# A retention, expert and gating chain on one core: scaled key rows made by TensorE and ScalarE from the turned keys, values on ScalarE's DMA queue, early weight splits moved around the routing

**Profile.** One profiled execution on the slowest core, in us unless ns is written; L12 is line 12 of the kernel. 1 busy time (PEld: TensorE's weight loads), 2 busy tenths in 40 slices (PEclk: granted clock), 3 DMA queues, 4 the chain that ended last, 5 costly groups with the idle time before them and its releaser, 6 DMA issues.

```text
span 709.5 us, 13917 instructions
## 1 busy us (share of the span) xinstructions
PE 640.6 (90%) x4899; PEld 558.0 (79%) x4900; DVE 278.6 (39%) x508; ACT 196.5 (28%) x398; POOL 377.0 (53%) x215
## 2 busy tenths in 40 slices
PE   5767868679699499999999999999999999999997
PEld 4767767568488388888888888878898998998996
DVE  4445645784032123243232232324646057037031
ACT  0322222431232022212222122224444244234212
POOL 3534222648476999999999996889402002000000
PEclk7698989858899799999999999999999999999999
DMA  9998996555864444444444454342202102200102
GB/s 207 211 215 199 209 211 193 160 162 150 282 209 120 137 130 141 139 136 144 137 142 136 134 149 129 97 119 90 61 1 75 60 1 60 75 1 0 61 1 75
DMA packets 59498, 87.94 MB, mean 124 GB/s; under 512 B 5197, under 2 KB 33169, under 8 KB 59345
## 3 DMA queue, kind: packets, MB, share of 16 engines
q1 hardware_dynamic: 41313, 63.73, 33.8%
q10 hardware_dynamic: 14704, 12.34, 5.6%
q0 software_dynamic: 3440, 11.27, 5.5%
HBM read 71.32 MB, written 17.84 MB: 126 GB/s over the span
## 4 chain that ended last, share of the span: by engine, by line
PE 73%; issue 8%; DVE 5%; POOL 5%; DMA 5%; SPq 2%; ACT 1%; POOLq 0%; DVEq 0%; ACTq 0%
PE ps L933 26%; PE ps L923 21%; DMA xg<-x_rows,slot_token 3%; PE ps L819 3%; PE ps L850 3%; PE ps L835 3%; PE ps L970 2%; PE ps L788 2%; PE ps L930 2%; PE ps L921 2%; PE ps L924 2%; PE ps L934 2%; DMA eye_k<-in_k_n 2%; POOL xg L661 2%; PE ps L1111 1%
## 5 line engine op out<-in xcount | busy, mean ns | idle before, releaser
L684 POOL TENSOR_TENSOR w_lo<-stage,w_hi 128x1024 f32 x48 | 114.9, 2393 | 8.0 <-POOL w_hi L682 8.0
L682 POOL TENSOR_TENSOR w_hi<-stage,zero 128x1024 f32 x48 | 92.4, 1925 | 5.7 <-PE ps L934 5.7
L923 PE MATMUL ps<-w_lo,w_hi 128*128 128x288 f32 (+1 forms) x252 | 86.0, 341 | 0.0
L1545 DVE TENSOR_TENSOR xt_lo<-ps,xt_hi 128x512 fp32r<-128x512 f32 x25 | 17.3, 692 | 145.9 <-ACT xt_hi L1221 145.9
L933 PE MATMUL ps<-w_lo,xt_hi 128*128 x184 | 74.3, 404 | 0.0
L624 POOL TENSOR_TENSOR eye_k<-eye_k,consts_sb 64x1024 f32<-64x1024 f32 (+2 forms) x18 | 38.2, 2151 | 65.3 <-DMA eye_k<-in_k_n 65.3
L933 PE MATMUL ps<-w_lo,ht_hi 128*128 x184 | 72.8, 396 | 0.0
L923 PE MATMUL ps<-w_hi,w_lo 128*128 128x288 f32 (+1 forms) x189 | 64.6, 342 | 0.0
L923 PE MATMUL ps<-w_hi 128*128 128x288 f32 (+1 forms) x189 | 64.6, 342 | 0.0
L933 PE MATMUL ps<-w_hi,ht_hi 128*128 x161 | 63.7, 396 | 0.0
L933 PE MATMUL ps<-w_hi,ht_lo 128*128 x161 | 63.6, 395 | 0.0
(11 more groups left out here) (206 smaller groups left out, 1458.3 us busy)
## 6 DMA issues: line engine op xcount, KB each, us to landing
stage<-in_w SPq DMA_DIRECT2D x64, 512.0 KB, 3.6
y_slots<-y_sb ACTq DMA_DIRECT2D x24, 256.0 KB
x_rows<-x_sb ACTq DMA_DIRECT2D x8, 576.0 KB, 9.2
out<-out_sb SPq DMA_DIRECT2D x16, 256.0 KB, 2.0
k_pad<-in_k_t SPq DMA_DIRECT2D x14, 288.0 KB, 5.0
q_probs<-in_q_t SPq DMA_DIRECT2D x14, 288.0 KB, 6.2
state_v<-in_v_n SPq DMA_DIRECT2D x14, 288.0 KB, 7.8
eye_k<-in_k_n SPq DMA_DIRECT2D x14, 256.0 KB, 9.4
```

Of the source, the lines that this page charges most:

```text
L682: nc.gpsimd.tensor_tensor(hi, stage[:, j % HP, :], zero[:, 0:1].broadcast_to([P, PIECE]), ALU.add).then_inc(hi_done, 1)
L684: nc.gpsimd.tensor_tensor(lo, stage[:, j % HP, :], hi.bitcast(F32), ALU.subtract).then_inc(split_done, 1)
L923: nc.tensor.matmul(to, *p, start=False, stop=False)
```

**Timings so far.**

| | before |
|---|---|
| three executions | 706.47, 709.71, 711.23 us |
| profiled execution, its own time | 711.25 us |
| span of its profile | 709.5 us |
| granted TensorE clock, mean | 0.942 |
| busy: PE, DVE, ACT, POOL | 640.6, 278.6, 196.5, 377.0 us |
| DMA moved | 87.94 MB, mean 124 GB/s |

**Reference program.**

```python
ret = scale * (q @ k.T) * where(rel >= 0, gamma ** rel, 0)      # 8 heads of 64
x = (ret @ v) as (4, 576, 512)
logits = x @ w_gate;  stay = sigmoid(x @ w_local) >= 0.5          # 8 experts
e = previous e if stay and s > 0 else argmax(logits)
y = softmax(logits)[e] * (relu(x @ w1[e]) @ w2[e])               # 512 -> 1024 -> 512
h = relu(y @ w_in);  u, v = halves(h)
out = (u * (w_spatial @ layernorm(v) + b_spatial)) @ w_out
```

**Patch.** Each chunk's key rows now come from the transposed keys in `k_pad`, by four products with the identity (`turn_keys`), which ScalarE copies out with the decay as its scale (`scale_keys`). `k_n` is not read any more, and the scaled keys have two buffers instead of three. The decay constants are stored once instead of three times (`inside`, `q_decay`) or 128 times (`k_decay`). The values are loaded by ScalarE's queue, two banks of PSUM serve the turned keys and one (before: three) the turned rows. All of expert 0's pieces are loaded in the last three duos; GpSimd splits its first four, high and low, within attention, and the other four low parts among the first gathers, with the high ones on ScalarE ahead of its exponentials. Expert 1's last four pieces are split, high and low, by GpSimd, after gather 6 and before gather 7. The additions of the logits go from VectorE to GpSimd, but for the last. The index `U % 3` of the turned rows goes, and each unit waits for the copy of the one before.

```diff
+    add_const("k_decay", kd_np)
+    add_const("inside", inside_np)
...
-    add_const("q_decay", np.tile(qd_np, (1, 1, GRP)))
+    add_const("q_decay", qd_np)
...
-    eye_k = place("eye_k", [P, 3, 2, NC - 1, 2, DH], F32)
...
-        state_ps = ps[:, 4, 0:2 * DH]
-        turn_ps = ps[:, 5:8, 0:2 * (P + G)]
+        keys_ps = ps[:, 4:6, 0:2 * WIDE]
+        state_ps = ps[:, 6, 0:2 * DH]
+        turn_ps = ps[:, 7, 0:2 * (P + G)]
...
+            def load_k(n, cols, here):
+                for ab in range(2):
+                    sp.dma_start(k_pad[0:DH, n % 2, ab, :, cols], by_width(k_t, n, ab)[:, :, cols]).then_inc(here, 16)
+            def load_q(n, cols, here):
+                for ab in range(2):
+                    sp.dma_start(q_probs[0:DH, n % 3, ab, :, cols], by_width(q_t, n, ab)[:, :, cols]).then_inc(here, 16)
+            load_k(0, slice(0, WIDE), k_first)
+            load_q(0, slice(0, WIDE), q_first)
...
             for n in range(1, DUOS):
...
                 if n >= 2:
+                    sp.wait_ge(keys_turned, (NC - 1) * (n - 1))
...
-                for ab in range(2):
-                    sp.dma_start(k_pad[0:DH, u, ab, :, :], by_width(k_t, n, ab)).then_inc(k_here[u], 16)
+                load_k(n, slice(0, S), k_here[n % 2])
...
-                if n >= 3:
-                    sp.wait_ge(state_sum, (NC - 1) * (n - 2))
-                for ab in range(2):
-                    sp.dma_start(k_rows(r, ab), by_token(k_n, n, ab)[:, 0:NC - 1, :]).then_inc(kn_here[r], 16)
-                if n >= 2:
-                    sp.wait_ge(out_ready, NC * (n - 1))
-                for ab in range(2):
-                    sp.dma_start(v_rows(u, ab), by_token(v_n, n, ab)).then_inc(v_here[u], 16)
+                load_q(n, slice(0, S), q_here[n % 3])
...
-            for m in range(EARLY - HP):
+                if n >= DUOS - 3:
+                    for m in range(2 * (n - DUOS + 3), 2 * (n - DUOS + 4) if n < DUOS - 1 else NP_E):
+                        weights_in(m)
+            sp.dma_start(b_rows[:, :], b_spatial.rearrange("(a s) -> a s", a=1).broadcast_to([P, S])).then_inc(bias_in, 16)
+            for m in range(NP_E, EARLY - HP):
                 weights_in(m)
-            sp.dma_start(b_rows[:, :], b_spatial.rearrange("(a s) -> a s", a=1).broadcast_to([P, S])).then_inc(bias_in, 16)
             sp.wait_ge(lists_ready, 1)
...
-            def scale_k(n, ab, chunks):
...
-                rows = eye_k[DH:P, r, ab, chunks, :, :].rearrange("p c h e -> p c (h e)")
-                shape = list(rows.shape)
-                nc.gpsimd.tensor_tensor(rows, rows, k_decay_c[DH:P, hp:hp + 1, :].broadcast_to(shape), ALU.mult).then_inc(k_scaled, 1)
...
+            def weights_lo(m):
+                hi = early_piece(w_hi, m)
+                pool.wait_ge(hi_early, m - HP + 1)
+                nc.gpsimd.tensor_tensor(early_piece(w_lo, m), stage[:, m % HP, :], hi.bitcast(F32), ALU.subtract).then_inc(split_done, 1)
+            def weights_both(m, nth):
+                hi = early_piece(w_hi, m)
+                pool.wait_ge(stage_in[m % HP], 16 * (m // HP + 1))
+                nc.gpsimd.tensor_tensor(hi, stage[:, m % HP, :], zero[:, 0:1].broadcast_to([P, PIECE]), ALU.add).then_inc(hi_done, 1)
+                pool.wait_ge(hi_done, nth)
+                nc.gpsimd.tensor_tensor(early_piece(w_lo, m), stage[:, m % HP, :], hi.bitcast(F32), ALU.subtract).then_inc(split_done, 1)
...
-            for n in range(1, DUOS):
...
-                for ab in range(2):
-                    scale_k(n, ab, slice(0, NC - 1))
...
-            for m in range(NP_E):
-                weights_lo(m)
+            pool.wait_ge(zero_ready, 1)
+            for n in range(DUOS - 1):
+                add_logits(n)
+                if n >= DUOS - 1 - HP:
+                    m = n - (DUOS - 1 - HP)
+                    weights_both(m, m + 1)
+            def gather(t):
+                nc.gpsimd.indirect_dma_start(xg[:, t, :], None, x_rows, bass.IndirectOffsetOnAxis(ap=slot_token[:, t:t + 1], axis=0)).then_inc(x_gather[t % 4], 16)
+            def gathered(t):
+                pool.wait_ge(x_gather[t % 4], 16 * (t // 4 + 1))
+                pool.sem_inc(x_gathered, 1)
...
-            AHEAD = 3
-            for t in range(TILES + AHEAD):
-                if t < TILES:
-                    nc.gpsimd.indirect_dma_start(xg[:, t, :], None, x_rows, bass.IndirectOffsetOnAxis(ap=slot_token[:, t:t + 1], axis=0)).then_inc(x_gather[t % 4], 16)
-                if t >= AHEAD:
-                    pool.wait_ge(x_gather[(t - AHEAD) % 4], 16 * ((t - AHEAD) // 4 + 1))
-                    pool.sem_inc(x_gathered, 1)
-                if 5 <= t < 5 + 2 * NP_E and t % 2:
-                    weights_lo(NP_E + (t - 5) // 2)
+            gather(0)
+            gather(1)
+            gather(2)
+            weights_lo(HP)
+            gathered(0)
+            gathered(1)
+            gather(3)
+            weights_lo(HP + 1)
+            gathered(2)
+            weights_lo(HP + 2)
+            gather(4)
+            gathered(3)
+            weights_lo(HP + 3)
+            gather(5)
+            gathered(4)
+            for m in range(NP_E, NP_E + HP):
+                weights_lo(m)
+            gather(6)
+            gathered(5)
+            for m in range(NP_E + HP, 2 * NP_E):
+                weights_both(m, m - 2 * HP + 1)
+            for t in range(7, TILES):
+                gather(t)
+                gathered(t - 1)
+            gathered(TILES - 1)
+            pool.sem_inc(hi_done, EARLY - 2 * HP)
...
+            def turn_keys(n, c):
+                u, G_ = n % 2, NG * n + c // GRP
+                at, t = c % GRP * CH, slice(c * CH, (c + 1) * CH)
+                if n == 0 and c == 0:
+                    pe.wait_ge(ident_in, 16)
+                if c % GRP == 0 and G_ >= 2:
+                    pe.wait_ge(keys_scaled, 2 * (G_ - 1))
+                for ab in range(2):
+                    for h in range(2):
+                        mm = nc.tensor.matmul(keys_ps[columns(h), G_ % 2, ab * WIDE + at:ab * WIDE + at + CH],
+                                              k_pad[:, u, ab, h, t], ident[:, 0:DH])
+                mm.then_inc(keys_turned, 1)
+            def scores_and_keys(n, c):
+                scores(n, c)
+                if c < NC - 1:
+                    turn_keys(n, c)
...
             def state_of(n, c):
-                u, r = n % 2, n % 3
+                u = n % 2
+                if c % GRP == 0:
+                    pe.wait_ge(keys_scaled, 2 * (NG * n + c // GRP + 1))
                 if c == 0:
-                    pe.wait_ge(k_scaled, 2 * n + (4 if n else 2))
...
-                if slot == 0 and U >= 3:
-                    pe.wait_ge(rows_copied, U - 2)
+                if slot == 0 and U:
+                    pe.wait_ge(rows_copied, U)
...
-                    mm = nc.tensor.matmul(turn_ps[columns(p), U % 3, slot * (P + G):(slot + 1) * (P + G)],
...
+            def turn_unit(n, k):
+                for tl in UNITS[k]:
+                    turn(n, tl)
...
-                scores(0, c)
+                scores_and_keys(0, c)
...
-                        scores((G_ + 2) // NG, (G_ + 2) % NG * GRP + s)
...
-                        for tl in ((), (7, 3), (8, 4))[s]:
-                            turn(n - 1, tl)
-                    elif g == 1:
-                        for tl in ((), (0,), (5,))[s]:
-                            turn(n, tl)
-                    elif g == 2:
-                        for tl in ((), (1,), (6, 2))[s]:
-                            turn(n, tl)
-            for tl in (7, 3, 8, 4):
-                turn(DUOS - 1, tl)
+                        scores_and_keys((G_ + 2) // NG, (G_ + 2) % NG * GRP + s)
+                    if g == 0 and s and n:
+                        turn_unit(n - 1, s + 1)
+                    elif g == 1 and s == 0 and n:
+                        turn_unit(n - 1, 4)
+                    elif g == 1 and s == 2:
+                        turn_unit(n, 0)
+                    elif g == 2 and s == 1:
+                        turn_unit(n, 1)
+            for k in (2, 3, 4):
+                turn_unit(DUOS - 1, k)
...
+            def load_v(n, chunks, here):
+                for ab in range(2):
+                    src = v_n[ds(pair(n, ab), 1)].rearrange("a (c j) r -> j (a c) r", j=CH)
+                    act.dma_start(state_v[DH:P, n % 2, ab, chunks, :, :].rearrange("p c h e -> p c (h e)"), src[:, chunks, :]).then_inc(here, 16)
+            act.dma_start(ident[:, :], consts_dram[:, 0:P]).then_inc(ident_in, 16)
+            load_v(0, slice(0, GRP), v_first)
             act.dma_start(consts[:, 0:K_END - P], consts_dram[:, P:K_END]).then_inc(k_decay_in, 16)
...
+            load_v(0, slice(GRP, NC), v_here[0])
...
+            def scale_keys(G_, h):
+                n, g = G_ // NG, G_ % NG
+                last = min(GRP * (g + 1), NC - 1)
+                rows, m = slice(h * DH, (h + 1) * DH), last - GRP * g
```

(135 more changed lines are left out.)

43 lines of the change are left out of this document (3 added, 40 removed).

**Effect.** New time over old: 1.038, so slower.

The kernel is slower: 735.0 us (median of four executions, 733.77 to 738.62) against 708.3 us of the kernel before (median of four, 706.47 to 711.23), a ratio of 1.038 with a 95% interval of 1.033 to 1.044. The profiled execution took 733.77 us, with a span of 731.9 us against 709.5 us. DMA moved 83.03 MB instead of 87.94.

The account below looks back on a forecast made before the run. The prediction took GpSimd's list of splits and gathers behind routing, up to expert 2's split, to end last ahead of the long run of expert tiles: 709.7 + 17, less some of the uncertain steps, 721 us, 698 to 735 in 8 cases of 10.

Parts of the forecast that it names:

- Attention, +5 us: Attention, paced by TensorE and its DMA: new products add 15 us, part of the stops go; net +5 us, within -8 to +18.
- The price of the new products: In attention, one more group of four products for each of 64 chunks: 64 x 0.24 = 15 us of TensorE work.
- part of TensorE's stops without a named cause would go: In attention, 512 KB less key rows per duo and no GpSimd scaling of them should remove part of the 3.67 us stops.
- Routing, -13 us: Routing: seven VectorE operations stretched beside GpSimd's splits; with these elsewhere some 13 us go, first gather from 158 to about 150 us.
- GpSimd's list: four splits of 4.4 us: Behind routing on GpSimd: 184 + 4 x 4.4 + 18 x 2.2 = 241 us where 224 stood; TensorE goes on at about 259 us.
- Less some of the uncertain steps, 721 us: Whole kernel: 709.7 + 17, lowered for some of the uncertain steps, to 721 us.
- The way to the other side: Earlier weights, faster gathers, GpSimd's old 64 us span; routing's 13 less attention's 5 us survive: 700 us. Faster by over 1%: 0.25.

**Why the prediction missed.**

It forecast 721 us (698 to 735), slower by over 1% with a chance of 0.53, against 709.7 us. The kernel takes 735.0 us, 26.7 us more than the 708.3 us of before, over twice the 11.3 us forecast: the direction and the mechanism were right, the size was not.

The main cause of the outcome is GpSimd's list of work between routing and the split of expert 2's weights, which grew from 66.2 to 93.6 us, so that TensorE waited 40.7 us for these weights instead of 8.9 us. Some 17.6 us of the growth are work that the change put on the list (four low and four high parts), and 9.8 us are time in which GpSimd is idle there. With the old order and the old division of work behind routing put back, and all else of the change kept, the kernel took 709.99 us, 1.002 times the time of before (0.9996 to 1.0044). With nothing changed but that three gathers are under way when GpSimd goes on, instead of one, it took 720.9 us, and the idle time on the list fell from 32.6 to 21.2 us. In all eight profiles the span ended 483.3 to 485.6 us after the start of expert 2's split, whatever lay ahead.

Step by step:

- **Attention, +5 us (within -8 to +18).** It ended 11.4 us later in the profiled run, 6 to 11 us in six traces with the same attention. The price of the new products was right: 0.23 us for each of 64 groups, 15 us; a run that made them twice, executed once, ended attention 15.4 us later still. Right too was that part of TensorE's stops without a named cause would go: behind the first 18 us they summed to 23.6 us before and to 16.7 to 20.2 us in the six traces. Not seen were the waits of the turned rows for their single bank, 9.5 us (8.3 to 10.3 us in the six). Whether a second bank would bring that time back wasn't tried. These terms sum to more than the 11.4 us measured; the rest came back under a higher granted clock (1.00 instead of 0.75 from 20 to 40 us), which no run isolates.
- **Routing, -13 us.** Measured -14.5 us (29.3 to 14.8 us). VectorE's operation on 128x8 elements took 2.29 us while GpSimd split weights, and 0.17 us with the splits gone. With four of the splits put back into its stretch, routing took 20.7 us, but the kernel took 736.4 us, the same as without: what left routing had only moved down the same chain.
- **GpSimd's list: four splits of 4.4 us, then 18 gathers of 2.2 us, from 184 us on, so expert 2 at 241 us.** Each duration held within 1 us: 188.55 to 206.14 us for the splits (17.6 us), 206.14 us to the last landing at 246.3 us (242.49 + 3.76) for the gathers (40.1 us, forecast 39.6). The start did not: the weights came at 188.55 us, 4.5 us late, as the first gather had started at 155.0 us instead of 150; in three traces with this order the block began 33.5 to 34.0 us after the first gather, so the forecast's distance of 34 us was right and attention's size was not. And between the last landing and expert 2's split lie 2.3 us more, in which GpSimd reads the counts for its loop. The trace of before had the same gap (last gather issued at 217.73 us and landed 4.40 us later, at 222.1; split at 224.4 us), and the sum left it out, though it set its 241 us against a 224 us that held it. Expert 2's split began at 248.57 us, 7.6 us after the forecast, and TensorE went on at 266.3 us instead of 259.
- **"Less some of the uncertain steps, 721 us".** This is the step that failed. The sum was 709.7 + 17 = 726.7 us, and 5.7 us were taken off it with no row behind them, in the direction opposite to the one in which the sum then missed. In its place the runs show that nothing came back: expert 2's split began 24.2 us later than before, not 11.3 or 17 us, and the span behind it was 1.8 us shorter. 721 + 5.7 + 7.6 = 734.3 us, and 735.0 us were measured, at the upper edge of the range. That these agree so closely is partly luck, as the sum starts from 709.7 us and the median of before is 708.3 us.
- **The way to the other side (GpSimd keeps its old span of 64 us: 700 us).** Where that was nearly so, with the old order put back (69.4 us), the kernel took 710 us, not 700, though expert 2's split began 3.9 us earlier than before the change: the list's start had come forward by 7.1 us, and the four low parts of 2.4 us were in part made up by less waiting, so that it was 3.2 us longer. Even these 3.9 us do not show in the median, and the traces don't say why.

Why it costs so much to have only one gather under way when GpSimd goes on: in the chain of the changed kernel a gather of 256 KB takes 3.3 to 4.0 us from its issue to its landing, and GpSimd can issue one every 1.25 us. With three under way they follow each other in about 1.3 us, with one in about 2.1 us. The Trainium skill, page "DMA: Bandwidth & Descriptors", section "Anatomy of one DMA — SWDGE (gpsimd) path", calls the fixed part of a GpSimd DMA mostly completion latency, about 2 us, and by its fit 256 KB would take an estimated 2.6 us; the trace's 3.3 to 4.0 us are longer and decide.

**What to carry to other kernels.**

When work is moved off a serial section, follow the engine that it is moved to, instruction by instruction, until that engine's next output that someone waits for; here 14.5 us were won in routing and 27.3 us lost on the list of the engine that fed TensorE. Part the list into work and waiting, as the two need different cures. In such a list, waits for something that comes late (a DMA's landing, another engine's half of a split) cost only when nothing else stands between issue and wait: keep several transfers under way and spread the splits among them. And sum the rows of the list to the end, with the gaps between its last step and the next one, and let the total stand: a discount for doubt belongs in the range.

**What the runs showed of the hardware that was not expected.**

TensorE's stops without a named cause in attention, 0.6 to 3.8 us each before, sum to 23.6 us in nine stops before the change. With 0.5 MB less to load per duo and 256 products more they sum to 16.7 to 20.2 us in six to eight stops, in six traces, and with 512 products more to 20.3 us in six. They do not grow with the products, then, and whether it was the smaller load that shortened them no run isolates. What they wait for no run here shows.

TensorE was granted the lower of its two levels while it waited for expert 2, by the windows of the kernel after (window, PE busy, PEld, DVE, ACT, POOL busy, PEclk, DMA share, GB/s):

```profile
240.00:260.00 20.00, 0.00 (x0) 0.00 (x0) 0.00 (x0) 0.00 (x0) 12.82 (x8) 0.50 0.26 83
```

The granted clock is 0.50 of full speed, 1.2 GHz, in the 20 us without one product. Yet after a wait of 40.7 us the kernel needed no more time behind expert 2's split (483.3 us) than after one of 8.9 us (485.1 us), so the longer wait did not make the rest dearer.
